# An attention and mixture-of-experts kernel on one core: the first attention head's queries taken in two halves

### What does this kernel compute?

```python
q_assign = np.argmax(np.einsum('bhsd,hcd->bhsc', q_n, c_n), axis=-1)
k_assign = np.argmax(np.einsum('bhsd,hcd->bhsc', k_n, c_n), axis=-1)
mask = q_assign[:, :, :, None] == k_assign[:, :, None, :]
scores = scale * np.matmul(q, k.transpose(0, 1, 3, 2))
scores = np.where(mask, scores, -1000000000.0)
scores = scores - np.max(scores, axis=-1, keepdims=True)
attn = np.exp(scores)
attn = attn / (np.sum(attn, axis=-1, keepdims=True) + 1e-09)
return np.matmul(attn, v).astype(np.float32)
# then x = heads side by side; _moe_ref(x, ...); _moe2_ref(x, ...)
```

### What was edited?

Head 0 is worked in two halves of its queries. DVE takes three row maxima, makes the cap of the first 384 queries, takes the other three and makes the second cap (`cap_half`). PE does the six blocks of scores and products of the first half, and then those of the second half; the scores of a half use one bank of `ps_s`, by turns. The similarities of head 1 go from before the last maxima of head 0 to behind the first two half scores; the mask turn and the maxima of head 1 stand behind the first half's work. The places in PSUM of head 0's maxima, and the fillers, change with it.

```diff
--- before.py
+++ after.py
@@ -294,6 +294,11 @@
         max_taken = sem("max_taken")
         cap_chain = sem("cap_chain")
         nat_cap = sem("nat_cap")
+        nat_first = sem("nat_first")
+        cap_first = sem("cap_first")
+        scored_first = sem("scored_first")
+        exp_first = sem("exp_first")
+        pv_first = sem("pv_first")
         cap_full = sem("cap_full")
         cap_in = sem("cap_in")
         norm_chain = sem("norm_chain")
@@ -375,7 +380,7 @@
         def max_place(n, j):
 
             if n == 0:
-                return (ps_w[0], ps_s, ps_o)[j % 3]
+                return (ps_w[0], ps_s, ps_o, ps_w[0], ps_w[1], ps_w[0])[j]
             if n == 1:
                 return ps_w[j % 2]
             if group_of(n - 1) is not None:
@@ -751,6 +756,10 @@
                     act.wait_ge(s_done, T * h + j + 1)
                     if T * h + j >= 2:
                         act.wait_ge(pv_done, T * h + j - 1)
+                    if h == 0:
+                        nc.scalar.activation(probs[j % 2][:, HALF:S], ps_s[:, j % 2, 0:HALF], ACT.Exp,
+                                             scale=SCALE).then_inc(exp_done, 1)
+                        continue
                     nc.scalar.activation(probs[j % 2][:].rearrange("p (a c) -> p a c", a=2),
                                          ps_s[:, :, 0:HALF], ACT.Exp, scale=SCALE).then_inc(exp_done, 1)
 
@@ -777,14 +786,23 @@
                     save_o(i - 1)
                 if i == 0:
                     act.wait_ge(cap_full, 1)
-                    nc.scalar.copy(q1[0][D:D + C, :].rearrange("p (a c) -> p a c", a=2),
-                                   ps_w[0][0:C, :, 0:HALF]).then_inc(cap_in, 1)
-                    exps(i, range(1))
+                    nc.scalar.copy(q1[0][D:D + C, 0:HALF], ps_o[0:C, 1, 0:HALF]).then_inc(cap_first, 1)
+                    for j in range(T):
+                        if j == 2:
+                            sim_low(1)
+                        if j == 4:
+                            act.wait_ge(cap_full, 2)
+                            nc.scalar.copy(q1[0][D:D + C, HALF:S], ps_w[0][0:C, 1, 0:HALF]).then_inc(cap_in, 1)
+                        act.wait_ge(scored_first, j + 1)
+                        if j >= 2:
+                            act.wait_ge(pv_first, j - 1)
+                        nc.scalar.activation(probs[j % 2][:, 0:HALF], ps_s[:, j % 2, 0:HALF], ACT.Exp,
+                                             scale=SCALE).then_inc(exp_first, 1)
                     q_mask(i + 1)
-                    exps(i, range(1, T // 2))
+                    exps(i, range(T // 2))
                 elif 0 <= i < NH:
                     exps(i, range(T // 2))
-                if i + 2 < NH:
+                if i + 2 < NH and i != -1:
                     sim_low(i + 2)
                 if i == -2:
                     nc.scalar.preload_act_table_set("natural_log_exp_and_others")
@@ -972,6 +990,17 @@
                 nc.vector.tensor_reduce(row_max[:, j:j + 1], max_place(n, j)[:, :, 0:HALF], AX.XY,
                                         ALU.max).then_inc(max_taken, 1)
 
+            def cap_half(a):
+
+                ts = slice(a * (T // 2), (a + 1) * (T // 2))
+                dve.wait_ge(max_taken, (a + 1) * (T // 2))
+                nc.vector.tensor_scalar_max(row_cap[:, ts], row_max[:, ts], -BIG / 2).then_inc(cap_chain, 1)
+                nc.vector.tensor_scalar(empty[0][:, ts], row_max[:, ts], -BIG / 2, None, ALU.is_lt)
+                dve.wait_ge(cap_chain, a + 1)
+                nc.vector.scalar_tensor_tensor(natm[1][:, ts, 4 * C:], natm[0][:, ts, 0:C].bitcast(F32), -BIG,
+                                               last(row_cap[:, ts], C), ALU.mult, ALU.subtract
+                                               ).then_inc((nat_first, nat_cap)[a], 1)
+
             def cap(n):
                 dve.wait_ge(max_taken, T * n + T)
                 nc.vector.tensor_scalar_max(row_cap[:], row_max[:], -BIG / 2).then_inc(cap_chain, 1)
@@ -1108,9 +1137,10 @@
                 turn_n, turn_m = 0 <= n < NH, m < NH
                 if i == -1:
                     k_mask(0)
-                    for j in range(T):
-                        row_maxima(0, j)
-                    cap(0)
+                    for a in range(2):
+                        for j in range(a * (T // 2), (a + 1) * (T // 2)):
+                            row_maxima(0, j)
+                        cap_half(a)
                     sim_add(1)
                     continue
                 if 1 <= i < NH:
@@ -1374,16 +1404,41 @@
 
                     pe.wait_ge(v_loaded[h % 3], 16 * (h // 3 + 1))
                     pe.wait_ge(o_saved, h)
-                for a in range(2):
+                for a in ((1,) if h == 0 else range(2)):
                     ins = nc.tensor.matmul(ps_o[0:D + 1, a, 0:HALF], v1[h % 3][:, j, 0:D + 1],
                                            probs[j % 2][:, a * HALF:(a + 1) * HALF],
                                            start=(j == 0), stop=(j == T - 1))
                 ins.then_inc(pv_done, 1)
 
-            def cap_turn(h):
-
-                pe.wait_ge(nat_cap, h + 1)
-                turn(ps_w[0], natm[(h + 1) % 2][:, :, 4 * C:], C, ident_r[:]).then_inc(cap_full, 1)
+            def cap_half(a):
+
+                pe.wait_ge((nat_first, nat_cap)[a], 1)
+                place = (ps_o, ps_w[0])[a]
+                for t in range(T // 2):
+                    ins = nc.tensor.matmul(place[0:C, 1, t * P:(t + 1) * P], natm[1][:, a * (T // 2) + t, 4 * C:],
+                                           ident_r[:], start=True, stop=True)
+                ins.then_inc(cap_full, 1)
+
+            def half_scores(a, j):
+
+                if a == 0 and j >= 2:
+                    pe.wait_ge(exp_first, j - 1)
+                elif a == 1 and j < 2:
+                    pe.wait_ge(exp_first, T - 1 + j)
+                elif a == 1:
+                    pe.wait_ge(exp_done, j - 1)
+                kk, qq = slice(j * P, (j + 1) * P), slice(a * HALF, (a + 1) * HALF)
+                nc.tensor.matmul(ps_s[:, j % 2, 0:HALF], k0[0][:, kk], q0[0][:, qq], start=True, stop=False)
+                nc.tensor.matmul(ps_s[:, j % 2, 0:HALF], k1[0][0:D + C, kk], q1[0][0:D + C, qq],
+                                 start=False, stop=True).then_inc((scored_first, s_done)[a], 1)
+
+            def half_products(j):
+
+                pe.wait_ge(exp_first, j + 1)
+                if j == 0:
+                    pe.wait_ge(v_loaded[0], 16)
+                nc.tensor.matmul(ps_o[0:D + 1, 0, 0:HALF], v1[0][:, j, 0:D + 1], probs[j % 2][:, 0:HALF],
+                                 start=(j == 0), stop=(j == T - 1)).then_inc(pv_first, 1)
 
             def mask_turn(n):
 
@@ -1469,43 +1524,61 @@
                 pe.wait_ge(qmask_in, 1)
                 pe.wait_ge(kmask_in, 1)
                 for j in range(T):
+                    if j == 3:
+                        keep_busy(2, ps_w[1][:, 1, :])
+                        pe.wait_ge(max_taken, 1)
                     if j == T - 1:
-                        similarities(1)
-                    if j >= 3:
-                        keep_busy(2, ps_w[1][:, 1, :])
-                        pe.wait_ge(max_taken, j - 2)
+                        pe.wait_ge(max_taken, 2)
+                        keep_busy(11, ps_s[:, 1, :])
+                        pe.wait_ge(max_taken, 4)
                     maxima(0, j)
-                keep_busy(14, ps_w[1][:, 1, :])
 
             def first_scores():
 
-                cap_turn(0)
-                keep_busy(6, ps_w[1][:, 1, :])
-                scores(0, 0)
+                cap_half(0)
+                keep_busy(4, ps_s[:, 1, :])
+                pe.wait_ge(cap_first, 1)
+                half_scores(0, 0)
+                half_scores(0, 1)
+                pe.wait_ge(max_taken, T - 1)
+                similarities(1)
+                half_products(0)
+                half_scores(0, 2)
+                half_products(1)
+                half_scores(0, 3)
+                cap_half(1)
+                half_products(2)
+                half_scores(0, 4)
+                half_products(3)
+                half_scores(0, 5)
+                half_products(4)
                 mask_turn(1)
-                scores(0, 1)
+                pe.wait_ge(cap_in, 1)
+                half_scores(1, 0)
+                half_products(5)
+                half_scores(1, 1)
                 pe.wait_ge(qmask_in, 2)
                 pe.wait_ge(kmask_in, 2)
                 maxima(1, 0)
+                products(0, 0)
+                half_scores(1, 2)
                 maxima(1, 1)
-                products(0, 0)
-                scores(0, 2)
                 pe.wait_ge(max_taken, T + 1)
                 maxima(1, 2)
                 products(0, 1)
-                scores(0, 3)
+                half_scores(1, 3)
                 pe.wait_ge(max_taken, T + 2)
                 similarities(2)
```

(5 more changed lines are left out.)

### What did one profiled run look like?

How to read it: one execution, slowest core, us unless ns; L and a number is a source line. 1 busy time by engine, 2 the same in 40 slices (tenths; PEclk the granted TensorE clock), 3 DMA queues, 4 the chain that set the end, 5 groups by cost and what they waited for, 6 DMA issues and landing times. The chain is left out here.

```text
span 808.4 us, 12014 instructions
## 1 busy us (share of the span) xinstructions
PE 790.1 (98%) x4071; PEld 643.3 (80%) x4072; DVE 569.9 (70%) x1058; ACT 340.2 (42%) x510; POOL 403.2 (50%) x299
## 2 busy tenths in 40 slices
PE   8999999999999999999999999999999999999996
PEld 7677777777777668888888888788988998998994
DVE  6676767667676677445445454589998898988884
ACT  4343344344433442134444332364654554554452
POOL 4563456566650014889999776355223223322422
PEclk9999999999999997999999999999999999999999
DMA  6443433334420024878887667350000000000101
GB/s 170 115 100 106 122 86 105 85 105 108 121 57 13 20 105 109 268 240 262 272 261 251 215 208 235 126 174 1 0 1 33 8 1 6 34 1 1 40 0 40
DMA packets 51568, 84.94 MB, mean 105 GB/s; under 512 B 17088, under 2 KB 23232, under 8 KB 51520
## 3 DMA queue, kind: packets, MB, share of 16 engines
q1 hardware_dynamic: 33184, 37.20, 16.0%
q10 hardware_dynamic: 15856, 39.00, 15.2%
q0 software_dynamic: 2480, 8.13, 3.0%
HBM read 60.51 MB, written 10.49 MB: 88 GB/s over the span
## 5 line engine op out<-in xcount | busy, mean ns | idle before, releaser
L630 POOL TENSOR_TENSOR w_lo<-stage,w_hi 128x1024 fp32r<-128x1024 f32 x71 | 169.5, 2417 | 62.3 <-ACT w_hi L825 31.6
L689 POOL TENSOR_TENSOR g_lo<-t_g,g_hi 128x384 fp32r<-128x384 f32 x64 | 69.1, 1080 | 178.0 <-ACT g_hi L864 178.0
L1378 PE MATMUL ps_o<-probs,v 128*65 128x384 f32 x384 | 139.9, 486 | 0.0
L825 ACT CAST w_hi<-stage 128x1024 fp32r<-128x1024 f32 x70 | 73.1, 1050 | 146.0 <-POOL w_lo L630 61.5
L754 ACT ACTIVATE probs<-ps_s 128x768 f32<-128x768 f32 x96 | 77.8, 811 | 121.1 <-PE ps_s L1367 121.1
L972 DVE TENSOR_REDUCE row_max<-ps_w 128x1 f32<-128x768 f32 x92 | 87.6, 954 | 42.5 <-PE ps_w L1439 42.1
L1741 PE MATMUL ps_in<-x_hi,w_hi 128*128 128x384 f32 x256 | 84.5, 338 | 0.8 <-DVE x_hi L1309 0.8
L1741 PE MATMUL ps_in<-x_lo,w_hi 128*128 128x384 f32 x256 | 84.5, 338 | 0.1
L1741 PE MATMUL ps_in<-x_hi,w_lo 128*128 128x384 f32 x256 | 84.4, 337 | 0.0
L1378 PEld LDWEIGHTS ps_o<-probs,v 128*65 128x65 f32 x384 | 50.2, 137 | 38.7 <-issue 35.8
L1757 PE MATMUL ps_acc<-w_hi,g_hi 128*128 128x512 f32 x192 | 77.4, 403 | 3.1 <-ACT g_hi L864 1.7
(11 more groups left out here) (251 smaller groups left out, 1660.8 us busy)
## 6 DMA issues: line engine op xcount, KB each, us to landing
stage<-in_moe_w_dram ACTq DMA_DIRECT2D x56, 512.0 KB, 4.3
zkq<-in_kq_dram SPq DMA_DIRECT2D x16, 384.0 KB, 3.4
q<-k SPq DMA_DIRECT2D x30, 192.0 KB, 3.3
x_in<-xb SPq DMA_DIRECT2D x17, 256.0 KB, 4.4
y_rows<-y_sb SPq DMA_DIRECT2D x16, 256.5 KB, 4.0
stage<-in_moe_w_dram SPq DMA_DIRECT2D x8, 512.0 KB, 4.6
stage<-in_moe_w_in_dram ACTq DMA_DIRECT2D x8, 512.0 KB, 4.2
stage<-in_moe_w_out_dram ACTq DMA_DIRECT2D x8, 512.0 KB, 5.0
```

The lines of the kernel that those rows point to most:

```text
L630: nc.gpsimd.tensor_tensor(w_lo[par][:, c, :], stage[:, c % STAGES, :], w_hi[par][:, c, :].bitcast(F32), ALU.subtract).then_inc(w_ready, 1)
L689: nc.gpsimd.tensor_tensor(g_lo[s % GATES][:], t_g[:], g_hi[s % GATES][:].bitcast(F32), ALU.subtract).then_inc(g_ready, 1)
L825: nc.scalar.copy(w_hi[par][:, c, :], stage[:, c % STAGES, :]).then_inc(w_hi_done, 1)
L1378: ins = nc.tensor.matmul(ps_o[0:D + 1, a, 0:HALF], v1[h % 3][:, j, 0:D + 1], probs[j % 2][:, a * HALF:(a + 1) * HALF], start=(j == 0), sto ...
```

### How long did it take before?

| what | value |
|---|---|
| time, median of 3 | 808.93 us (808.65 to 810.62) |
| the profiled execution: time, span | 810.12 us, 808.4 us |
| PE busy | 790.1 us (98%) |
| DVE busy | 569.9 us (70%) |
| ACT busy | 340.2 us (42%) |
| POOL busy | 403.2 us (50%) |
| granted PE clock, mean | 0.992 |
| first instruction of the maxima of head 0 (PE) | 14.41 us |
| opening turn of head 1's iteration (`both_turn(1)`) | 37.83 us |

### What was expected?

PE and DVE were taken as nearly level at head 1's turn, with PE bounding the kernel behind it. The later turn, less what is given back, added 1.9 us to 808.9 us: 810.8 us, range 808.4 to 812.2.

### Faster or slower?

New time over old: 1.0023, so close to no change.

The changed kernel takes 811.03 us (median of 22 runs, 809.28 to 814.62), the kernel before 809.44 us (22 runs, 807.71 to 811.11): ratio 1.0023, 95% interval 1.0015 to 1.0031. The ratio agrees with that of the means of the 22 runs, 811.30 and 809.47 us: the change costs about 1.8 us by the means, 1.59 us by the medians, and the lowest times differ by 1.57 us. The time lies inside the forecast range and close to the forecast 810.8 us.

The account below looks back on a forecast made before the run.

Parts of the forecast that it names:

- PE and DVE are nearly level there, and behind it PE bounds the kernel.: At the turn opening head 1's iteration (37.83 us), PE waits only 0.28 us for DVE's cap; behind it PE bounds.
- The first half scores come at 20.5 us, 2.1 us earlier, because the last maxima stand ahead of the cap's turn and wait for the fourth row maximum.: Head 0's start: sixth block of maxima waits for fourth row maximum, about 19.2 us; scores at 20.5 instead of 22.59 us.
- 11.9 us of work then lie ahead of the third head's similarities, which start at 32.4 us.: PE ahead of head 2's similarities: half scores, half products, similarities, turns, maxima, products, about 11.9 us; start moves 2.1 us later.
- The DVE chain behind them is unchanged at about 7.5 us, so the turn comes at 39.9 us.: DVE work from head 2's similarities to head 1's cap and turn stays about 7.5 us; turn 2.1 us later.
- PE waits nearly 2 us ahead of the turn.: Ahead of the turn that opens head 1's iteration, PE waits nearly 2 us, where it had waited 0.28 us.
- 0.65 us less of products in the next iteration give back 0.1 to 0.3 us.: Head 1's iteration: 0.65 us less of last products falls into the wait for the cap's copy, giving back 0.1 to 0.3 us.
- Halves cost PE nothing more.: Head 0's work in two halves: PE's work stays the same, only its order moves.

### Why was the prediction right?

The forecast was a loss of 1.9 us, 810.8 us with a range of 808.4 to 812.2 us. Measured were 811.03 us and a ratio of 1.0023 (1.0015 to 1.0031): 1.59 us more than before by the medians, about 1.8 us by the means.

The main cause, outright: PE does more work ahead of the third head's similarities, which start 2.1 us later (32.34 against 30.24 us by their weight load), and DVE's chain to the second head's cap hangs on them. PE's weight loads stand idle for 2.30 us ahead of the turn that opens the second head's iteration, where it had been 0.28 us (its matmuls for 1.64 us, where they had no wait), and the turn comes 1.7 us later. When two reductions in that DVE chain were shortened by 0.4 us each, the turn came 0.79 us earlier and the wait of the weight loads fell to 1.50 us; in the kernel before, the same shortening moved the turn by 0.06 us. With the same halves, but the second head's similarities put back and its masks and maxima and the third head's similarities ahead of later halves' work, the kernel took 809.89 us, ratio 1.0001 (0.9993 to 1.0010).

Point by point:

- *PE and DVE are nearly level there, and behind it PE bounds the kernel.* Right. The delay at the turn, 1.81 us, was still 1.67 us at the end of the attention 264 us later.
- *The first half scores come at 20.5 us, 2.1 us earlier, because the last maxima stand ahead of the cap's turn and wait for the fourth row maximum.* Right in mechanism; 20.75 us and 1.8 us. The matmuls of these maxima start at 19.39 us, behind the row maximum.
- *11.9 us of work then lie ahead of the third head's similarities, which start at 32.4 us.* 32.34 us by their weight load; the work took 11.6 us. The terms as listed add up to 12.0 us, and two of them were off against each other: a half product takes 0.50 us between weight loads and not 0.65 us, a half score 0.50 us and not 0.36 us.
- *The DVE chain behind them is unchanged at about 7.5 us, so the turn comes at 39.9 us.* 7.3 us and 39.64 us. The 7.5 us hold from the similarities' start on PE; from their sum on DVE, which the forecast names as the chain's start, it is 5.63 us before (32.20 to 37.83 us) and 5.38 us after (34.26 to 39.64 us).
- *PE waits nearly 2 us ahead of the turn.* 2.30 us for the weight loads, 1.64 us for the matmuls.
- *0.65 us less of products in the next iteration give back 0.1 to 0.3 us.* 0.17 us: the wait for the cap's copy behind the turn takes the rest.
- *Halves cost PE nothing more.* Right for a pair: a half block of products and of scores takes 1.00 us, a whole one 2.00 us.

The path was right, and the close hit of the number is in part luck. The start was 0.25 us later than forecast, the work 0.3 us and the chain 0.2 us shorter, so the turn's delay came out at 1.81 us (1.68 us without the 0.13 us that this execution was late before the change acts) instead of 2.1 us. And 810.8 us were reckoned from 808.93 us, the median of 3 runs, where 22 runs gave 809.44 us.

Two parts of the change share the delay, by one trace of each kernel. With the second head's similarities put back ahead of the first head's last maxima, and PE's idle time there filled, the turn was 0.80 us later than in the kernel before, counted from the first maxima, against 1.68 us in the changed kernel. So 0.88 us are the moved similarities: 1.4 us of PE work that had filled a wait and that now stand among work on the path. The other 0.80 us come with the halves; that it is the first half's products and scores ahead of the second head's masks is the likely reading. With the masks and what follows them moved up, the turn was 0.58 us late, although the clock was at 0.5 for 3.4 us in that execution.

The range had to cover something that the forecast didn't name. TensorE's granted clock falls to half for some microseconds in places that change from one execution to the next. With the similarities put back and no fillers it was at 0.5 from about 20.4 to 27.3 us, and the turn came at 41.47 us instead of 38.96 us. The profiled execution of the changed kernel had no such fall there, and its fall from 315.7 us was 3.3 us shorter than that of the kernel before, which gave back 1.4 us of its delay, so that the two profiled spans, 808.4 and 808.3 us, show no loss. In a second profiled execution, whose fall there was as long as before the change, the delay was 1.78 us behind it.

The traces account for 1.54 us, about the difference of the medians. The means differ by more because a part of the changed kernel's runs lies above 812 us (6 of 22, and 4 of 12 on another chip; none of the kernel before). All of them have a mean granted clock of 0.991 or less, so a longer fall of the clock is a part of these runs. It is not the whole loss: at the same mean clock of 0.993, on one chip, the changed kernel takes 810.00 to 810.84 us and the kernel before 808.25 to 809.50 us. What makes the clock fall longer in them stays open. They remained when PE's idle time ahead of the first scores was filled (2 of 11) and when its wait ahead of the turn was filled (3 of 11), there were none with the shortened reductions and none with the masks moved up (11 runs each), and no profile caught one of them.

### What carries over to other kernels?

A piece of work that starts earlier gains nothing by itself: ask what it pushes back, and whether that feeds another engine's chain. Here PE's total work was the same, but a second engine's serial chain of 5.4 us hung on one item of it, and that item came 2.1 us later. When the work of two stages is interleaved, put what feeds the other engine first and the work that nobody waits for (here the products) into the waits. And for an effect of 0.2% compare places in the trace that lie right behind the change, counted from a common start: one pair of spans was equal within 0.1 us, while the turn was off by 1.7 us.

### What did the runs show of the hardware?

- TensorE's clock fell to 0.5 in stretches where PE had been busy for most of the time. With the similarities put back, PE was busy for 4.93 of the 6 us from 14 to 20 us, with no idle time longer than 0.44 us, and the fall came at 20.4 us; in the kernel before with two shorter maxima it was busy for 5.60 of the 6 us, and the fall came at 19.3 us. In the kernel before itself PE was busy for 5.60 us of the same stretch too, in the changed kernel for 4.74 us, and in neither did the clock fall by 28 us. Nor did it fall in the changed kernel with two shorter maxima, where PE's matmuls stood idle for 2.31 us ahead of 21.25 us.
- The Trainium skill, page "TensorE: Matmul & The Clock Gate", section "Part 1: The HAM clock gate", states that the clock follows how busy the array has recently been. The traces agree only in part: of these stretches the one with the longest idle time had no fall, and of two with the same busy time one had a fall. It also states that the number of matmuls at the lower clock, at the start of a kernel, varies between runs of one kernel. Here it is the mean granted clock of the whole kernel that varies, between 0.988 and 0.995 in the changed kernel's 22 runs.
- A fall at or behind the wait of 2.3 us, seen in two of the five traces with it, cost 0.9 us in one execution (17.41 against 16.54 us between turns) and 2.8 us in another (19.3 us).
- A reduction of 128 x 768 elements from PSUM takes DVE 0.94 to 0.96 us, one of 128 x 384 takes 0.54 us: half of the elements saves 0.4 us. The Trainium skill, page "VectorE: DVE Perf Modes", section "The TRN2 errata", gives 120 cycles and one for each element from PSUM at 0.96 GHz, which is an estimate of 0.93 and 0.53 us; the trace agrees.
- In one execution an operation of DVE that otherwise takes 0.21 us took 1.76 us (the first half's cap, in the changed kernel with two shorter maxima), and the first half scores came 1.4 us later by it. It was seen once and its cause stays open.
